# One early load moved up, and the last pair of dense chunks handled chunk by chunk

## The edit

On SyncE, the load of the third positions (m = 2) now follows the first x and v, ahead of two waits and of the second x and v. In the dense stage, the last pair (p = 511) is no longer rounded and subtracted in one operation of 780 columns each, but in two of 390. Their results are signalled by two new semaphores, and VectorE takes both low parts. TensorE waits for each chunk's high part, multiplies it by both weights, then waits for its low part and multiplies that last.

```diff
             load_pos(1)
             load_x(0)
+            load_pos(2)
             sp.wait_ge(pos_loaded[1], 16)
             load_x(1)
             sp.wait_ge(xv_loaded[1], 16)
-            load_pos(2)
             load_x(2)
...
             def back(q):
                 i, j, p = q // FC, q % FC, q // 2
-                if q % 2 == 0:
-                    if p == CHUNKS // 2 - 1:
-                        pe.wait_ge(gl_dve, p // 2 + 2)
-                    else:
-                        pe.wait_ge(gl_pool if p % 2 else gl_dve, p // 2 + 1)
+                last = p == CHUNKS // 2 - 1
+                if last:
+                    pe.wait_ge(gh_last, q % 2 + 1)
+                elif q % 2 == 0:
+                    pe.wait_ge(gl_pool if p % 2 else gl_dve, p // 2 + 1)
...
-                pe.matmul(ps, weight(W2H, j), high, start=(j == 0), stop=False)
-                pe.matmul(ps, weight(W2H, j), low, start=False, stop=False)
-                mm = pe.matmul(ps, weight(W2L, j), high, start=False, stop=(j == FC - 1))
+                if last:
+                    pe.matmul(ps, weight(W2H, j), high, start=(j == 0), stop=False)
+                    pe.matmul(ps, weight(W2L, j), high, start=False, stop=False)
+                    pe.wait_ge(gl_last, q % 2 + 1)
+                    mm = pe.matmul(ps, weight(W2H, j), low, start=False, stop=(j == FC - 1))
+                else:
+                    pe.matmul(ps, weight(W2H, j), high, start=(j == 0), stop=False)
+                    pe.matmul(ps, weight(W2H, j), low, start=False, stop=False)
+                    mm = pe.matmul(ps, weight(W2L, j), high, start=False, stop=(j == FC - 1))
...
+            def g_high_last(h):
+                p = CHUNKS // 2 - 1
+                act.wait_ge(gf_ready, 2 * p + h + 1)
+                act.activation(gh[:, p % GP, h, 0:W], gf[p % FP][:, h, 0:W], ACT.Copy).then_inc(gh_last, 1)
...
                 if q < CHUNKS:
                     negative(q)
-                if q % 2 == 0 and q >= 2:
+                if q % 2 == 0 and 2 <= q < CHUNKS:
                     g_high(q // 2 - 1)
+                if q >= CHUNKS - 1:
+                    g_high_last(q - CHUNKS + 1)
...
+            def g_low_last(h):
+                p = CHUNKS // 2 - 1
+                dve.wait_ge(gh_last, h + 1)
+                dve.tensor_tensor(gl[:, p % GP, h, 0:W], gf[p % FP][:, h, 0:W], gh[:, p % GP, h, 0:W].bitcast(F32),
+                                  ALU.subtract).then_inc(gl_last, 1)
...
                 if q < CHUNKS:
                     activate(q)
-                if q % 4 == 2 or q == CHUNKS:
+                if q % 4 == 2:
                     g_low(q // 2 - 1)
+                if q >= CHUNKS - 1:
+                    g_low_last(q - CHUNKS + 1)
```

More of the change, by code:

```diff
@@ L229, in build @@
         gl_pool = sem("gl_pool")
+        gh_last = sem("gh_last")
+        gl_last = sem("gl_last")
         o_ready = sem("o_ready")
```

## The program it belongs to

```python
h_filt = (np.maximum(pos_emb @ w1, 0.0) @ w2) * np.exp(-0.01 * pos)[:, None]
u = x * v                                   # batch 2, seq 12480, d_model 128
y = irfft(rfft(u, n=2*S) * rfft(h_filt, n=2*S))[:, :S, :]
t = (x * y).reshape(B * S, D)               # 24960 tokens
h = t @ w_in                                # d_ff 2048
g = np.maximum(h, 0.0) + alpha * np.minimum(h, 0.0)
out = g @ w_out
```

## Where the time went without the edit

| | |
|---|---|
| time, median of 3 runs (lowest, highest) | 1660.81 us (1658.25, 1661.95) |
| profiled execution: its time, its span | 1662.8 us, 1661.0 us |
| TensorE matmul busy | 1640.1 us, 99% |
| VectorE busy | 1340.3 us, 81% |
| ScalarE busy | 1190.7 us, 72% |
| share of TensorE in the chain that ended last | 94% |
| granted clock | 1.00 |

### Profiler output for the unedited kernel

How to read it: one execution, slowest core, us unless ns; L and a number is a source line. 1 busy time by engine, 2 the same in 40 slices (tenths; PEclk the granted TensorE clock), 3 DMA queues, 4 the chain that set the end, 5 groups by cost and what they waited for, 6 DMA issues and landing times.

```text
span 1661.0 us, 27022 instructions
## 1 busy us (share of the span) xinstructions
PE 1640.1 (99%) x9550; PEld 1578.4 (95%) x9550; DVE 1340.3 (81%) x2109; ACT 1190.7 (72%) x2265; POOL 481.8 (29%) x261
## 2 busy tenths in 40 slices
PE   8999999999899999999999999999999999999999
PEld 7899888778799999999999999999999999999998
DVE  5756998999778888788887888878888788887886
ACT  3344666677577777777777777777777777777776
POOL 0000000000034444334443344433444334443333
PEclk9999999999999999999999999999999999999999
DMA  8979689996511111111112111121111211112100
GB/s 226 293 241 297 188 243 302 281 255 184 165 36 55 45 45 45 58 51 45 45 45 63 52 45 45 45 63 46 45 45 45 66 49 45 45 45 64 45 20 15
DMA packets 158926, 167.66 MB, mean 101 GB/s; under 512 B 10440, under 2 KB 136936, under 8 KB 158792
## 3 DMA queue, kind: packets, MB, share of 16 engines
q1 hardware_dynamic: 158272, 165.75, 33.7%
q10 hardware_dynamic: 520, 0.18, 0.1%
HBM read 115.10 MB, written 50.79 MB: 100 GB/s over the span
## 4 chain that ended last, share of the span: by engine, by line
PE 94%; DMA 2%; DVE 2%; ACT 1%; issue 1%; SPq 0%; ACTq 0%; DVEq 0%
PE f_ps L647 11%; PE o_ps L664 11%; PE o_ps L662 11%; PE f_ps L649 11%; PE f_ps L648 11%; PE o_ps L663 11%; PE a_ps L542 7%; PE b_ps L614 4%; PE y_ps L638 3%; PE x_ps L571 3%; PE y_ps L637 3%; PE x_ps L572 3%; PE x_ps L573 3%; DMA bd<-Bs 1%; PE a_ps L526 1%
## 5 line engine op out<-in xcount | busy, mean ns | idle before, releaser
L922 DVE SCALAR_TENSOR_TENSOR gf<-ng,oma,f_ps 128x390 f32<-128x390 f32 x1024 | 611.7, 619 | 161.5 <-ACT ng L771 153.8
L506 POOL TENSOR_TENSOR gl<-gf,gh 128x780 fp32r<-128x780 f32 x255 | 481.2, 1887 | 867.4 <-ACT gh L775 867.4
L771 ACT ACTIVATE ng<-f_ps 128x390 f32<-128x390 f32 x1024 | 501.3, 490 | 205.3 <-PE f_ps L649 190.7
L775 ACT ACTIVATE gh<-gf 128x780 fp32r<-128x780 f32 x512 | 438.7, 857 | 72.4 <-DVE gf L922 67.9
L647 PE MATMUL f_ps<-zh,wa 128*128 128x390 f32 x1024 | 354.4, 346 | 1.9 <-DVE zl L912 1.9
L662 PE MATMUL o_ps<-gh,wa 128*128 128x390 f32 x1024 | 349.2, 341 | 2.7 <-DVE gl L927 1.5
L664 PE MATMUL o_ps<-gh,wa 128*128 128x390 f32 x1024 | 347.9, 340 | 0.0
L649 PE MATMUL f_ps<-zh,wa 128*128 128x390 f32 x1024 | 347.9, 340 | 0.0
L663 PE MATMUL o_ps<-gl,wa 128*128 128x390 f32 x1024 | 346.6, 338 | 0.0
L648 PE MATMUL f_ps<-zl,wa 128*128 128x390 f32 x1024 | 346.2, 338 | 0.0
L927 DVE TENSOR_TENSOR gl<-gf,gh 128x780 fp32r<-128x780 f32 x257 | 249.9, 972 | 67.5 <-ACT gh L775 59.5
(11 more groups left out here) (75 smaller groups left out, 1832.9 us busy)
## 6 DMA issues: line engine op xcount, KB each, us to landing
xvb<-in_xv SPq DMA_DIRECT2D x64, 392.0 KB
fm<-dft SPq DMA_DIRECT2D x91, 256.0 KB, 3.4
bd<-Bs SPq DMA_DIRECT2D x90, 256.0 KB, 3.5
pq<-bd SPq DMA_DIRECT2D x122, 182.0 KB
spill<-sp_sb SPq DMA_DIRECT2D x72, 192.0 KB, 4.0
A<-spill SPq DMA_DIRECT2D x36, 384.0 KB, 5.3
xgb<-in_xg SPq DMA_DIRECT2D x64, 195.0 KB, 2.9
out<-ob SPq DMA_DIRECT2D x64, 195.0 KB, 2.0
```

What stands on the lines that cost most here:

```text
L506: pool.tensor_tensor(gl[:, p % GP, :, 0:W], gf[p % FP][:, :, 0:W], gh[:, p % GP, :, 0:W].bitcast(F32), ALU.subtract).then_inc(gl_pool, 1)
L771: act.activation(ng[:, q % NR, 0:W], f_ps[:, q % FR, 0:W], ACT.Relu, scale=-1.0).then_inc(ng_ready, 1)
L775: act.activation(gh[:, p % GP, :, 0:W], gf[p % FP][:, :, 0:W], ACT.Copy).then_inc(gh_ready, 1)
L922: dve.scalar_tensor_tensor(gf[p % FP][:, q % 2, 0:W], ng[:, q % NR, 0:W], oma[:, j:j + 1], f_ps[:, q % FR, 0:W], ALU.mult, ALU.add).then_i ...
```

## Timing with the edit

Run time stayed within half a per cent, down by 0.17%.

| | before | after |
|---|---|---|
| median of 20 runs | 1662.08 us | 1658.8 us |
| lowest, highest | 1658.15, 1665.84 us | 1655.69, 1662.5 us |
| profiled execution: its time, its span | 1662.8, 1661.0 us | 1658.59, 1656.8 us |

The ratio is 0.9983, with a 95% interval of 0.9975 to 0.9991: faster by 1.5 to 4.2 us. The median of before over 20 runs lies 1.3 us above the one of 3 runs that the prediction started from.

The account below looks back on a forecast made before the run. TensorE was taken to bound the kernel at both ends of the change, apart from two gaps. From 1660.81 us, 0.7 at the front and 1.1 at the end came off: 1659.0 us, range 1657.2 to 1660.8.

Parts of the forecast that it names:

- The sum: Whole kernel: 1660.81 less 0.7 at the front and 1.1 at the end gives 1659.0 us, about 0.1%.
- The end, forecast 1.1 us: Last pair of the dense stage: splitting it closes TensorE's empty 0.99 us, 1.1 us off, nothing added to TensorE.
- The second low part was forecast ready before it is wanted: Last pair: second gl ends near 1655.9; TensorE, free near 1655.75, wants it five matmuls (0.9 us) later.
- The early load falls into empty room: Front, 6.0 to 8.4 us: DMA has room for about 400 KB, into which the third positions' 0.2 MB fall.
- The front, forecast 0.7 us: Fifth filter positions: the later DMA queue is shorter by 0.2 MB, about 0.8 us; counted as 0.7 us.
- If they hold up the first x and v, the wait absorbs that.: Front: if the early third positions delay the first x and v, the 2.63 us wait for the fifth positions absorbs it.
- Everything between should merely shift: Between the front and end gaps, where TensorE bounds the kernel: the work should only shift in time.
- The scatter: Whole time: the gain of about 0.1% is no more than the before runs scatter, 1658.25 to 1661.95 us.

Follow-up runs that it names:

- early throwaway: Kernel before plus a throwaway 0.2 MB copy of the third positions at the early load's place, real load left in its old place; one run, 1664.57 us.
- added matmuls, early load: Kernel before with the early load and eight small matmuls behind the first hidden matmul; 1661.58 us (11 runs), ratio 1.0007.
- added matmuls, without: Kernel before with the same eight small matmuls behind the first hidden matmul, no early load; 1664.14 us (8 runs), ratio 1.0021.

## Review

### Why the prediction was nearly right

**The main cause.** The kernel got 3.3 us faster (ratio 0.9983). Part one, the end: TensorE no longer stands empty for 0.99 us ahead of its last six matmuls, since each half of the last pair is rounded and subtracted as soon as it is there. This took 1.28 us off, the same in three profiles with the split: 3.51 us from the last matmul released by GpSimd to the last copy, against 4.78 or 4.79 us in the five without. Part two, the front: the 0.2 MB of the third filter positions no longer stand in the DMA queue ahead of the fifth, whose landing TensorE waited 2.63 us for. In all eight profiles the fifth positions were issued at 10.1 to 10.9 us. The profile gives the time from issue to landing, in the DMA views of the kernel before (10.8 to 10.95 us) and of the changed kernel (10.7 to 10.8 us), in this order:

```profile
pos<-in_posT SPq DMA_DIRECT2D x1, 196.0 KB, 9.8
```

```profile
pos<-in_posT SPq DMA_DIRECT2D x1, 196.0 KB, 8.1
```

With the early load it was 8.1, 8.2 and 9.3 us, without it 9.4, 9.8, 9.8, 10.1 and 11.6 us: 1.6 us less on average, and no overlap between the two groups. The fifth positions landed at 18.3 to 19.6 us with the early load, and at 19.7 to 22.1 us without.

Alone, neither part gave a ratio that clears its interval (the early load 0.9993, 0.9984 to 1.0003; the split 0.9995, 0.9986 to 1.0004). Together that is 2.0 us of the 2.8 us that the ratio of the whole stands for, and within its interval. So the two gains are shown in the traces; in the whole time they are shown only together.

**The sum.** Forecast were 1.8 us less and 1659.0 us; measured were 1658.8 us and 3.3 us less by the medians (2.8 by the ratio). That the time was met so closely is luck: before's median over 20 runs is 1662.08 us and not the 1660.81 of 3 runs that the sum started from. The gain itself was put too low.

**The end, forecast 1.1 us.** It measured 1.28. The forecast added the empty 0.99 us and the slower first matmul after it (0.45 us in place of 0.34). What it left out is that matmuls overlap in the pipeline: they follow each other by 0.18 us while each takes 0.34. In before, the first of the last six started 1.34 us after the matmul ahead of it (1656.75 and 1655.41), so the gap cost 1.16 us, not 0.99. The second low part was forecast ready before it is wanted, and was, by 0.5 us. So the new order of the matmuls earned nothing: with the old order kept and only the split made, the end took 3.51 us too.

**The early load falls into empty room.** It did. From 6.0 to 8.4 us the DMA engines moved 0.29 MB more than before.

**The front, forecast 0.7 us.** This is the step that failed. The prediction took the 2.63 us of wait and the landing at 20.75 us of one execution as fixed, and moved the landing by 0.2 MB at 250 GB/s, 0.8 us. The landing moved by more, about 1.7 us on average. Kernels without the early load were held up until 19.7, 20.3, 20.7, 20.8 and 22.1 us, so the wait was one draw. And TensorE's own arrival depends on its clock. At the full rate from 7.4 us on it was ready for the fifth positions at about 18.1 us. In the changed kernel it arrived at 19.3 us and with the early load alone at 21.2 us, after the positions had landed at 18.9 and 18.3 us: there the early landing was partly or wholly lost. These two executions ran at half the rate from the start (the first two matmuls of the filter in 1.57 us, where such a pair takes 0.93 at the full rate) until 10.6 and 13.8 us. The split alone and the split in the old order had risen early, fell to half the rate near 7.3 and 8.4 us, and could have begun at about 19.5 and 19.4 us. Why the gain of the whole time was larger than forecast is settled only so far: 0.2 us of it lie at the end, the rest at the front or in the scatter.

Whether the early load itself makes a late rise likelier is open. Both profiles with it and without added matmuls show one. But the kernel with a throwaway transfer in the same place had risen by 7.56 us.

The Trainium skill, in "TensorE: Matmul & The Clock Gate", section "What's actually happening", says that one and the same kernel shows a different number of slow matmuls from run to run. The traces are in line with it: kernels with the same code in the first stage differ. The 16 matmuls near 7.3 us took 1.12 us in before and in the split with the old order, and 2.03 us in the split alone.

**"If they hold up the first x and v, the wait absorbs that."** They landed at 8.0 to 8.7 us in the four profiles with a transfer behind them, at 7.6 to 8.1 in the four without. There was nothing to absorb: in no profile does a matmul's idle time end on them. The Trainium skill, in "DMA: Bandwidth & Descriptors", section "Two DMAs through the same engine are not ordered", says that descriptors of one queue of one DMA engine start in order but are pipelined; no trace here shows single descriptors, only the later landing.

**Everything between should merely shift.** From the start on the fifth positions to the end of the first stage it did: 140.7 to 141.0 us in six of eight profiles. The other two are the early throwaway (142.0) and the kernel with added matmuls and no early load (143.5, with half rate behind its long wait). Further on it did not. Microseconds of stretches, each from one profile: end of the first stage (the five filling matmuls begin), from there to the eight filling matmuls behind the second transform (as the chain that ended last has them), from there to the matmul that GpSimd's last `gl` releases, and from there to the last copy.

| kernel | first stage | second transform | dense | end |
|---|---|---|---|---|
| before | 161.47 | 273.06 | 1218.81 | 4.79 |
| the change | 160.10 | 270.51 | 1219.78 | 3.51 |
| early load alone | 162.14 | 270.71 | 1218.72 | 4.78 |
| split alone | 160.43 | 268.89 | 1218.95 | 3.51 |
| split, old order | 161.02 | 270.91 | 1219.38 | 3.51 |
| early throwaway | 162.69 | 271.28 | 1221.11 | 4.78 |
| added matmuls, early load | 160.36 | 270.11 | 1221.61 | 4.79 |
| added matmuls, without | 165.59 | 272.18 | 1221.22 | 4.78 |

Of the 4.2 us between the profiles of before and after, 2.55 lie in the second transform and -0.97 in the dense stretch, whose code is the same in all. The second transform scatters from 268.9 to 273.1 us. In before's chain of waits four transfers that store its output stand in it, in the changed kernel's one; but the split in the old order has four too, of 5.0 to 7.5 us, and took 270.9 us. So their number does not set the length. Three profiles with the early load average 270.4 us, five without 271.3; whether a few tenths of that are the change's is open.

**The scatter.** It was forecast to be no smaller than the gain. It was more than twice as large: 7.7 us between the lowest and the highest of 20 runs of before. This is why a ratio over 12 and 23 runs could not tell 1.28 us from nothing, while one stretch of one trace could.

### What to carry to other kernels

A wait read from one profile is one draw. Before a gain is taken from it, ask what else could be late in its place, and look at the durations of the same matmuls on both sides of every wait of TensorE: they tell whether its rate fell there, or had not yet risen. Where the wait is for a transfer, compare the time from issue to landing and not the wait: it does not depend on when TensorE arrives. Where a chain of round, subtract, multiply ends a kernel, handle its last piece in halves; the order in which TensorE then takes the parts needs no change as long as every part is there before it is wanted. A change of a microsecond in a kernel that scatters by several is settled by the length of a stretch between two events that bound it, in several traces, and the whole time only confirms the sign.

### What the runs showed of the hardware

- TensorE's rate near 7 us differed from execution to execution. With the first pair of filter matmuls (`r_ps`) in 1.57 us, and so still at half, it was at the full rate behind 1.60 us (before) and 1.72 us (the early throwaway) of empty time, and still at half behind 1.33 us (the change) and 1.98 us (the early load alone). With the pair in 0.85 us, at the full rate, it had fallen to half behind 2.49 us (the split alone). In the split with the old order it rose within the pair (1.22 us), and fell a microsecond behind its empty 1.66 us: the hidden pair at 8.20 took 1.49 us in place of 0.93.
- The length of an empty stretch alone does not decide. Behind 2.63 and 2.57 us near 20.7 us (before, the early throwaway) TensorE went on at the full rate; behind 3.52 us from 18.6 us on it was at half until 27.9 us.
- A profile's granted clock can read 1.00 where TensorE is at half. The changed kernel's shows 1.00 from 7 to 12 us although its 16 matmuls took 2.03 us in place of 1.12; the split alone shows 0.66 there with the same durations. The clock record of the changed kernel begins only with a rise at 10.6 us, that of the early load alone at 13.8 us, and the profile shows 1.00 ahead of that. The durations are the witness.
- Between the second transform and the dense stage the rate can fall too. The windows of the changed kernel and of the early load with added matmuls (us, TensorE busy and matmuls, clock, DMA share, GB/s), in this order:

```profile
436.00:444.00 8.00, 5.69 (x30) 0.79 0.39 113
```

```profile
436.00:444.00 8.00, 5.15 (x25) 0.73 0.37 107
444.00:452.00 8.00, 7.47 (x36) 0.85 0.58 175
```

In before it stayed at 1.00 through both stretches. The dense stretch is 1218.7 to 1219.0 us where TensorE kept its rate there and 1219.4 to 1221.6 where it did not.
- Both kernels with added matmuls had TensorE at its full rate at 7.4 us, and neither was faster than before. That the added matmuls did this is not shown: two of six profiles without them had it there and kept it too, and in the one without the early load the rate had risen before they began (the hidden pair in 0.85 us). Both have dense stretches of 1221 us and more, with the later fall of the clock in them. Whether the added matmuls make that likelier was not tried.
